# Natural-layout k and q in five shared parts per head, and the output scale on another engine

### Which function is being tuned?

```python
def _attn_ref(q, k, v, beta):
    B, H, S, D = q.shape                       # 4, 8, 768, 48
    k_n = k / (np.linalg.norm(k, axis=-1, keepdims=True) + 1e-06)
    state = np.zeros((B, H, D, D), dtype=np.float32)
    y = np.zeros_like(q)
    for t in range(S):
        kt, vt, bt = (k_n[:, :, t], v[:, :, t], beta[:, :, t, None])
        y[:, :, t] = np.einsum('bhd,bhde->bhe', q[:, :, t], state)
        v_old = np.einsum('bhde,bhd->bhe', state, kt)
        state = state + bt[:, :, :, None] * np.einsum('bhd,bhe->bhde', kt, vt - v_old)
    return y.astype(np.float32)

def reference(...):
    x = attn_out in (B, S, H * D)              # y, heads side by side
    x = _moe_ref(x, ...)                       # angles, token mix, channel product
    return _moe2_ref(x, ...)                   # layer norm, two products with a relu
```

### What was edited?

`nat` has been three blocks of 128 columns per chunk, k as (high, low), k as (low, high) and q as (high, low), with 64 columns for each part of a head. Now each head has five parts of 64 columns: k high, k low, k high again, q high, q low. The three blocks of 128 that TensorE reads begin at column 0, 64 and 192. k low is therefore kept once, and GpSimd computes the low parts of k and of q in one subtraction (768 elements per partition) in place of three of 384; it now waits for the first of ScalarE's two casts, not for both. `fy` moves from VectorE to ScalarE, as an activation with a scale from memory, just ahead of `y_out`.

```diff
     STEPS = B * NCH
     RING = 3
     LEVELS = 6
+    PART_AT = (0, 64, 192)
+    NAT = 320
     TB = HD
     NB = B * S // TB
     assert HD == DT * P and NCH % RING == 0 and NCH % 2 == 0 and H == 8 and D == 48
...
             if i != i_last:
                 inverse_buffers(i)
 
-        nat = [sba(f"nat{i}", [P, 3, H, P], F16) for i in range(NCH)]
+        nat = [sba(f"nat{i}", [P, H, NAT], F16) for i in range(NCH)]
         wfull = [sba(f"wfull{i}", [P, 4, P], F32) for i in range(2)]
         ksq = sba("ksq", [P, H, D], F32)
         vraw = [sba("vraw0", [P, HD], F32)]
...
 
                 if a == 0:
                     wait(pe, nat_hi, b, 2 * NCH, 2 * o + 2)
-                    wait(pe, nat_lo, b, 2 * NCH, 2 * o + 2)
+                    wait(pe, nat_lo, b, NCH, o + 1)
                     wait(pe, w_ok, b, 4 * NCH, 4 * o)
                 else:
                     wait(pe, t1_sb, b, NCH, o)
                 tb = bank_tr[a][:, :].bitcast(F16)
                 for h in range(H):
-                    x = nc.tensor.transpose(tb[:, h * P:(h + 1) * P], nat[o % NCH][:, a, h, :], ident16[:, :])
+                    x = nc.tensor.transpose(tb[:, h * P:(h + 1) * P], nat[o % NCH][:, h, PART_AT[a]:PART_AT[a] + P], ident16[:, :])
                 x.then_inc(tr_mm, 1)
 
             def transpose_q(b, o):
                 wait(pe, stk_sb, b, 3 * NCH, 3 * o + 1)
                 tb = bank_tr[0][:, :].bitcast(F16)
                 for h in range(H):
-                    x = nc.tensor.transpose(tb[:, h * P:(h + 1) * P], nat[o % NCH][:, 2, h, :], ident16[:, :])
+                    x = nc.tensor.transpose(tb[:, h * P:(h + 1) * P], nat[o % NCH][:, h, PART_AT[2]:PART_AT[2] + P], ident16[:, :])
                 x.then_inc(tr_mm, 1)
 
             def gram(b, o, u):
...
                 for h in range(H):
                     for k, u in enumerate((ub_hi, ub_lo)):
                         for a in range(2):
-                            x = mm(head(bank_r[0], h), nat[c % NCH][:, a, h, :], head(u, h),
+                            x = mm(head(bank_r[0], h), nat[c % NCH][:, h, PART_AT[a]:PART_AT[a] + P], head(u, h),
                                    start=(h + k + a == 0), stop=(h == H - 1 and k + a == 2))
                 x.then_inc(s_mm, 1)
 
...
                 else:
                     v.tensor_tensor(state[:, :], bank_r[0][:, 0:HD], state[:, :], ALU.add).then_inc(s_ok, 1)
 
-            def y_scale(b, c):
-                wait(dve, y_ok, b, NCH, c)
-                v.tensor_tensor(fy[:, :], norms[c % NCH][:, H:H + 1], vmax[:, 2:3], ALU.mult)\
-                    .then_inc(fy_ok, 1)
-
             def zero_pads(x):
 
-                gaps = x[:, :, :, :].rearrange("p a h (two w) -> p (a h) two w", two=2)[:, :, :, D:P // 2]
+                gaps = x[:, :, :].rearrange("p h (five w) -> p (h five) w", five=5)[:, :, D:P // 2]
                 v.memset(gaps, 0.0).then_inc(pads, 1)
 
             def part_max(b):
...
                     z_evict(b, l, 5)
                 if levels and not prep:
                     theta_weights_lo(1)
-                if solve:
-                    y_scale(b, g)
 
             dve.wait_ge(const_ld, 16)
             v.tensor_copy(ident16[:, :], ident).then_inc(consts16, 1)
...
             reduce_angle(0, 0, 1)
             token_lo(1)
             reduce_angle(0, 0, 2)
-            y_scale(*last)
             z_low(0, 0, 0)
             token_lo(3)
             x_transposed(0, 0, 5)
...
             def natural_hi(b, o):
                 i = o % NCH
                 wait(act, knq_ok, b, NCH, o + 1)
-                cast(nat[i][:, 0:3:2, :, 0:D], knq[:, :, :, :], nat_hi)
-                cast(nat[i][:, 1, :, 64:64 + D], knq[:, 0, :, :], nat_hi)
+                cast(nat[i][:, :, :].rearrange("p h (five w) -> p h five w", five=5)[:, :, 0:4:3, 0:D],
+                     knq[:, :, :, :].rearrange("p a h d -> p h a d"), nat_hi)
+                cast(nat[i][:, :, P:P + D], knq[:, 0, :, :], nat_hi)
 
             def stack(b, o, a):
                 wait(act, tr_mm, b, 3 * NCH, 3 * o + a + 1)
...
             def t_evict(b, o, lv):
                 wait(act, t_mm, b, (LEVELS - 1) * NCH, (LEVELS - 1) * o + lv + 1)
                 cast(first_half(tri[o % RING], lv), compact(bank_t, lv), t_by_act)
+
+            def y_scale(b, c):
+                wait(act, y_ok, b, NCH, c)
+                wait(act, norm_ok, b, 3 * NCH, 3 * c + 2)
+                a_.activation(fy[:, :], norms[c % NCH][:, H:H + 1], ACT.Copy, scale=vmax[:, 2:3]).then_inc(fy_ok, 1)
 
             def y_out(b, c):
                 wait(act, fy_ok, b, NCH, c + 1)
...
                 if levels:
                     tt_evict(b, l, 5)
                 if solve:
+                    y_scale(b, g)
                     y_out(b, g)
 
             def before(g):
 
                 act.wait_ge(pads, 1 if g == -3 else ZEROS)
+                if g == 0:
+                    act.wait_ge(vscale, 3)
 
             slots(act, emit, before)
             last = (B - 1, NCH - 1)
...
             z_high(0, 0, 1)
             token_hi(4)
             token_hi(5)
+            y_scale(*last)
             y_out(*last)
             act.wait_ge(y_ok, STEPS)
             z_high(0, 0, 2)
...
                 i = o % RING
                 wait(pool, norm_ok, b, 3 * NCH, 3 * o + 3)
                 wait(pool, nat_hi, b, 2 * NCH, 2 * o)
-                wait(pool, nat_lo, b, 2 * NCH, 2 * o)
+                wait(pool, nat_lo, b, NCH, o)
                 g_.tensor_tensor(knq[:, :, :, :].rearrange("p a h d -> p (a h) d"),
                                  kq[i][:, :, :].rearrange("p a (h d) -> p (a h) d", h=H), bc(rnorms[:, :], 2 * H, D),
                                  ALU.mult).then_inc(knq_ok, 1)
 
             def natural_lo(b, o):
-                i = o % NCH
-                wait(pool, nat_hi, b, 2 * NCH, 2 * o + 2)
-                for a in (0, 2):
-                    lo = g_.tensor_tensor(nat[i][:, a, :, 64:64 + D], knq[:, a // 2, :, :], nat[i][:, a, :, 0:D],
-                                          ALU.subtract)
-                lo.then_inc(nat_lo, 1)
-                g_.tensor_tensor(nat[i][:, 1, :, 0:D], knq[:, 0, :, :], nat[i][:, 0, :, 0:D], ALU.subtract)\
-                    .then_inc(nat_lo, 1)
+                wait(pool, nat_hi, b, 2 * NCH, 2 * o + 1)
+                parts = nat[o % NCH][:, :, :].rearrange("p h (five w) -> p h five w", five=5)
+                g_.tensor_tensor(parts[:, :, 1:5:3, 0:D], knq[:, :, :, :].rearrange("p a h d -> p h a d"),
+                                 parts[:, :, 0:4:3, 0:D], ALU.subtract).then_inc(nat_lo, 1)
 
             def scaled_v(b, c):
                 wait(pool, v_ld[c % RING], b, 16 * (NCH // RING), 16 * (c // RING + 1))
```

### What did one profiled run look like?

The page is one execution under the profiler, slowest core; times in us unless marked ns, Lnnn a source line. Parts: engine busy times, 40 slices in busy tenths (PEclk is TensorE's granted clock), DMA queues, the critical chain, the costliest instruction groups (busy, mean ns, idle before and its releaser), DMA issues.

```text
span 1050.1 us, 27624 instructions
## 1 busy us (share of the span) xinstructions
PE 899.1 (86%) x10771; PEld 836.3 (80%) x10771; DVE 652.6 (62%) x1013; ACT 515.9 (49%) x889; POOL 546.8 (52%) x484
## 2 busy tenths in 40 slices
PE   2688878787878787768979899798999999999998
PEld 1577767676767676658979889798899999999998
DVE  6788889788978897779581753815433333333331
ACT  3578888688868887656341331404422322322320
POOL 4679898789878989455452422513222222222210
PEclk9789999899999999989999999999999999999999
DMA  8011211121212113023101020025010110110100
GB/s 293 2 41 33 63 41 56 35 63 34 62 35 63 38 58 115 9 87 111 46 35 57 7 82 0 30 83 176 34 39 16 37 39 15 34 41 15 35 19 23
DMA packets 36908, 55.13 MB, mean 52 GB/s; under 512 B 6464, under 2 KB 33344, under 8 KB 36800
## 3 DMA queue, kind: packets, MB, share of 16 engines
q1 hardware_dynamic: 36800, 53.59, 15.9%
HBM read 39.42 MB, written 14.16 MB: 51 GB/s over the span
## 4 chain that ended last, share of the span: by engine, by line
PE 37%; POOL 22%; issue 21%; DVE 15%; ACT 3%; POOLq 1%; DVEq 0%; DMA 0%; SPq 0%; ACTq 0%
PE bank L829 11%; PE bank L830 11%; PE bank L831 11%; POOL alo L1767 6%; POOL nat L1745 3%; POOL beta_mask L1729 3%; DVE r L1242 3%; POOL nat L1748 2%; POOL vs_t L1754 2%; DVE turns L1238 2%; POOL ksq L1724 1%; POOL ub_t L1774 1%; DVE z L1250 1%; DVE r L1240 1%; DVE turns L1236 1%
## 5 line engine op out<-in xcount | busy, mean ns | idle before, releaser
L1679 ACT ACTIVATE h_hi<-bank 128x384 fp32r<-128x384 f32 x96 | 47.3, 492 | 148.8 <-PE bank L831 148.7
L1067 DVE TENSOR_TENSOR zt<-bank,const 128x512 f16<-128x512 f32 x144 | 98.8, 686 | 30.9 <-PE bank L647 29.6
L1767 POOL TENSOR_TENSOR alo<-wfull,ahi 128x512 f16<-128x512 f32 x96 | 111.4, 1163 | 4.3 <-ACT ahi L1419 4.3
L1368 DVE SCALAR_TENSOR_TENSOR h_lo<-bank,h_hi 128x384 fp32r<-128x384 f32 x96 | 53.2, 557 | 93.6 <-ACT h_hi L1679 93.6
L829 PE MATMUL bank<-xn_hi,w_hi 128*128 128x384 f32 x288 | 96.3, 335 | 4.0 <-issue 2.6
L829 PE MATMUL bank<-wtok,z 128*128 128x384 f32 x288 | 97.5, 338 | 2.5 <-DVE z L1250 1.5
L831 PE MATMUL bank<-wtok,z 128*128 128x384 f32 x288 | 96.7, 336 | 0.0
L830 PE MATMUL bank<-wtok,z 128*128 128x384 f32 x288 | 96.6, 336 | 0.0
L831 PE MATMUL bank<-h_hi,w_lo 128*128 128x384 f32 x288 | 96.3, 334 | 0.0
L829 PE MATMUL bank<-h_hi,w_hi 128*128 128x384 f32 x288 | 96.3, 334 | 0.0
L830 PE MATMUL bank<-h_lo,w_hi 128*128 128x384 f32 x288 | 96.3, 334 | 0.0
(11 more groups left out here) (173 smaller groups left out, 2847.8 us busy)
## 6 DMA issues: line engine op xcount, KB each, us to landing
kq<-k_tokens SPq DMA_DIRECT2D x24, 192.0 KB, 2.5
kq<-q_tokens SPq DMA_DIRECT2D x24, 192.0 KB, 2.6
vall<-v_tokens SPq DMA_DIRECT2D x4, 1152.0 KB, 12.0
vraw<-v_tokens SPq DMA_DIRECT2D x24, 192.0 KB, 2.8
x_attention<-y_t SPq DMA_DIRECT2D x24, 192.0 KB, 1.9
xn<-x_attention SPq DMA_DIRECT2D x4, 1152.0 KB, 5.9
x_second<-ut SPq DMA_DIRECT2D x24, 192.0 KB, 1.9
x<-x_second SPq DMA_DIRECT2D x8, 576.0 KB, 4.1
```

The lines of the kernel that those rows point to most:

```text
L1067: v.tensor_tensor(first_half(zt[lv], lv), compact(bank_z, lv), mask, ALU.mult).then_inc(z_sb, 1)
L1368: v.scalar_tensor_tensor(h_lo[:, f, :], banks[2 + f % 3][:, 0:TB], 0.0, h_hi[:, f, :].bitcast(F32), ALU.max, ALU.subtract).then_inc(hlo_ok, 1)
L1679: a_.activation(h_hi[:, f, :], banks[2 + f % 3][:, 0:TB], ACT.Relu).then_inc(hhi_ok, 1)
L1767: g_.tensor_tensor(alo[o % RING][part], wfull[u % 2][:, :, :], ahi[o % RING][part], ALU.subtract)\
```

### How long did it take before?

| what | value |
|---|---|
| time, median of 3 runs (lowest to highest) | 1053.11 us (1050.71 to 1053.56) |
| the profiled execution's own time | 1051.96 us |
| its span | 1050.1 us |
| TensorE matmul busy | 899.1 us (86%) |
| VectorE busy | 652.6 us (62%) |
| ScalarE busy | 515.9 us (49%) |
| GpSimd busy | 546.8 us (52%) |

### What happened to the run time?

Change in run time: +1.2%.

The changed kernel takes 1064.71 us (median of 4, 1064.05 to 1067.07), against 1052.37 us for the kernel before (with one more execution than in the table ahead, four in all). The ratio is 1.0122, with a 95% interval of 1.01 to 1.0145: it is 1.2% slower, where 1042 us had been forecast. The profiled execution took 1067.07 us, its span 1065.2 us, 15.1 us longer than before. The clock that TensorE was granted is not the main cause: an execution of before at a mean of 0.972 of full speed took 1053.13 us, one of after at 0.973 took 1064.10.

What follows compares the result with a forecast made beforehand. The prediction took GpSimd's nearly full queue ahead of the state's low part, awaited by TensorE, to bound the attention's 24 serial slots. 10 us from 20 slots and about 1 from four gave 1053.1 - 11 = 1042 us, range 1028 to 1050.

Steps and rivals of the forecast that it cites:

- The step that failed: Attention: ScalarE's queue and VectorE's chain before the state's high part stay unchanged, so the low part comes 0.5 us earlier.
- The cost of the subtraction: GpSimd in the attention: one subtraction of 768 elements takes about 1.66 us, where three took 3.40 us per slot.
- The gain forecast from GpSimd's freed time: Attention: the state's low part comes 0.5 us earlier in 20 of 24 slots, 10 us, plus about 1 us from four.
- The later blocks: Blocks after the attention: unchanged, and starting earlier by the same amount, 11 us.
- The output scale: Attention: nothing counted for the 1.15 us taken off VectorE; about 0.2 us on ScalarE, into a gap.
- The other side that was named: Attention: ScalarE becomes the pace, about 0.25 us more per slot, GpSimd waits for the high part; 1059 us; slower 0.10.

### Why was the prediction wrong?

The main cause of the slowdown is that the single subtraction of 768 elements on GpSimd holds up an operation of VectorE that stands on the path: the in-place fp16 add that completes the transposed start of the inverse. It went from 1.27 to 2.01 us per slot, 17.3 us over its 24 executions. With the subtraction cut into two of 384 and nothing else changed, the add took 1.30 us, a plain slot 16.43 us in place of 17.15, and the kernel 1040.97 us. With the single subtraction moved one place later in GpSimd's order, the add took 0.73 us on average and the kernel 1034.27 us, where the kernel before, run beside both, took 1050.56.

In a plain slot the sum closes: 16.86 us before, less the 0.43 that the two halves gained, plus 0.72 for the add (17.3/24), make the 17.15 measured. The three slots between batches lost 2.3 to 2.7 us each, 7.3 of the 15.6 us from the first product with beta to the last, and most of that is something else. There VectorE's copy of `vs_t`, for which ScalarE waits, took 1.67 to 1.96 us in place of 0.90. It began after GpSimd had begun to multiply `beta_mask`, where before it had begun ahead of it. With two subtractions this happened in one of the three (copy 1.83 us, slot 17.95 us) and not in the two others (0.61 us, 16.14 us). It looks like the same kind of wait, met because the operations had shifted, but no run changed the copy alone. Some 2.5 us more, in other slots, were not split; the granted clock was 0.95 of full speed in the attention after, 0.97 before.

Point by point:

- **The step that failed** was that the change leaves alone the chain on VectorE and ScalarE in front of the high part of the state, which GpSimd needs for the low part. No instruction of that chain was edited, but one in it became 0.74 us longer, because a longer GpSimd operation ran beside it. VectorE's ends show it: after the change the subtraction ended at 286.98 us in one slot and the add, which had begun at 285.52, at 287.53, that is 0.55 us later. So the high part came later, and GpSimd, freed of 0.9 us per slot where 1.7 had been forecast, waited for it 1.3 us in most slots.
- The Trainium skill has the rule, in "SBUF — State Buffer", section "Who interferes with whom": a VectorE instruction with two inputs in SBUF contends with a GpSimd instruction that reads SBUF, and the one that comes second is blocked until the first ends. The traces agree: the add took 0.69 us when it began with GpSimd idle and 2.01 us behind the subtraction, while a multiply with one operand in PSUM stayed at 0.68 us.
- **The cost of the subtraction** was estimated at 1.66 us. That was right for the operation by itself: 1.65 us where it ran with no such operation beside it. Beside the multiply and the add it read 2.07 us, and the `a_lo` behind it 1.60 in place of 1.16. These records contain the wait.
- **The gain forecast from GpSimd's freed time**, about 0.5 us per slot and 11 us in all, is about what the two halves gave, where the add kept its length: 0.43 us in a plain slot, and a ratio of 0.9915 on 1050.56 us, or 9 us. The sum for a plain slot above fits if the single subtraction gave this too and the add then cost more.
- **The later blocks** were to start earlier by the same amount and take the same time. In the profiled executions they took 568.2 to 569.8 us from the last output on in the four kernels with the new layout, and 572.8 and 574.3 us in the two with the old one. One execution of each doesn't show why.
- **The output scale** was counted as nothing on VectorE and off the path on ScalarE. With it alone moved, the ratio was 0.9985 (0.9966 to 1.0005): right in the kernel before. It took 0.29 us on ScalarE, where 0.2 had been estimated. Whether it adds a little beside the single subtraction is open: without it the kernel took 1060.22 us, and the intervals overlap.
- **The other side that was named**, ScalarE becoming the pace through the scale, gave about 1059 us, near the 1064.71 measured, but that is luck: the scale alone costs nothing. Its second half, GpSimd's gain ending in a wait for the high part, is what the trace shows, but the delay came from VectorE.

The trace of before held the hint. The scale, a product of 128x1 elements, took 1.15 us on VectorE at the median and 0.14 at the shortest. In one slot it began at 276.10 us and ended at 277.25, when GpSimd's `a_lo` ended (277.24):

```profile
276.09 1.15 POOL L1767 TENSOR_TENSOR alo<-wfull,ahi 128x512 f16<-128x512 f32 x1
```

The duration was taken as the operation's cost, without asking why so small a product is so long.

### What carries over to other kernels?

An operation on GpSimd is priced here not only by its length but by what VectorE starts while it runs: before merging several into one, look which VectorE operations with two SBUF operands fall inside it, and whether one is on the path. A duration that varies between executions of one instruction (0.69 to 2.01 us here), or is long for its size, can hold a wait that no idle column shows. The order can be the remedy: moving the merged operation by one place took the kernel from 1064.71 to 1034.27 us.

### What did the runs show of the hardware that was not expected?

The wait is inside the instruction's own duration on both engines. Before, VectorE's multiply and add took about 1.23 and 1.28 us in the steady slots; only where the add begins with GpSimd idle does it show its own 0.69 us. So even the kernel before had some 0.6 us of wait in the add of each slot. How much of it was on the path isn't shown: from the kernel with two subtractions to the one with the moved subtraction the add became 0.6 us shorter and a plain slot 0.31 us, but GpSimd's work differs there too.

Who begins first decides, by hundredths of a microsecond. In two slots of before (69.41 and 86.26 us) the output scale began 0.02 us ahead of `a_lo` and took 0.14 us. In 18 slots it began 0.01 to 0.02 us after it and took 1.15 us, until `a_lo` ended.

A copy with one operand seems to be met too: the fp32 copy of `vs_t` into `r_t`, SBUF to SBUF, once per batch, began at 274.27 us after the change while GpSimd multiplied `beta_mask` (273.93 to 275.83), and ended at 276.04. These copies over the whole execution, before and then after:

```profile
L1079 DVE COPY r_t<-vs_t 128x384 f32<-128x384 f32 x4 | 4.5, 1122 | 0.0
```

```profile
L1081 DVE COPY r_t<-vs_t 128x384 f32<-128x384 f32 x4 | 7.2, 1795 | 0.0
```

That is 4 x 0.67 = 2.7 us more in the whole execution. The section "Who interferes with whom" of "SBUF — State Buffer" in the Trainium skill lists copies among the operations that can contend with GpSimd, when their operands meet its conditions; no run isolated this one.
